# Attention stage: tensor-engine products of a chunk regrouped by tile shape, logits one chunk later, routing of up to six chunks at once

### Which function is being tuned?

```python
# attention; r, k, v, w: (4, 8, 768, 48), u: (8, 48)
for t in range(S):
    cur = einsum('bhd,bhe->bhde', u[None] * kt, vt)
    y[:, :, t] = einsum('bhd,bhde->bhe', rt, state + cur)
    state = wt[:, :, :, None] * state + einsum('bhd,bhe->bhde', kt, vt)
x = y.transpose(0, 2, 1, 3).reshape(3072, 384)
# first mixture: 8 experts, w1 (8, 384, 1024), w2 (8, 1024, 384)
logits = xn @ en.T / tau                 # rows and embeddings normalized
expert_idx = argmax(logits, axis=1)
out[mask] = gate_w[mask, None] * (relu(x[mask] @ w1[e]) @ w2[e])
# second mixture: logits = x @ w_gate, taken greedily, 384 rows an expert, same two products
```

### Which lines change?

TensorE's main loop takes a chunk's products in another order: scores, diagonal sums (and `scored`), values, update, and then everything of full shape. The logits of a chunk are formed two chunks after it in place of one, from a second buffer of `x_tr`. Jobs are of 2, 6, 6, 6, 3 and 1 chunks in place of seven of 3, one of 2 and one of 1; the four in the loop are logit copy, `choose`, `counts` and `place` of one chunk, the one with `scored`. `counts` has fewer and wider products. ScalarE takes its work in another order, GpSimd scatters two chunks in each of three chunks' time, the ring of rows has 12 slots in place of 9.

```diff
-G = 3
-JOBS = [range(t, t + G) for t in range(0, NT - G, G)] + [range(NT - G, NT - 1), range(NT - 1, NT)]
+G = C
+JOBS = [range(max(t - G, 0), t) for t in range(2, NT, C)] + [range(NT - 4, NT - 1), range(NT - 1, NT)]
+ROUTED = 3
+IN_LOOP = len(JOBS) - 2
-RB = 3
+RING = 2 * G
-AHEAD_FROM = 6 * G, 7 * G
+AHEAD_FROM = JOBS[2][-1] + 1, JOBS[3][-1] + 1
-    x_tr = sb("x_tr", [P, KD, P], F32)
+    x_tr = sb("x_tr", [P, 2, KD, P], F32)
...
@@ GpSimd @@
-        for t in range(-2, NT + G + 3):
+        for t in range(-2, JOBS[IN_LOOP][0] + ROUTED + 3):
             if t + 2 < NT:
                 decay_r(t + 2)
...
-            if t >= G + 3:
-                scatter(t - G - 3)
+            for job in JOBS[0:IN_LOOP]:
+                n = 2 * (t - job[-1] - ROUTED - 1)
+                for u in job[max(n, 0):max(n + 2, 0)]:
+                    scatter(u)
+        for u in JOBS[IN_LOOP]:
+            scatter(u)
+        bad_w = flag(pool)
+        scatter(NT - 1)
...
@@ ScalarE, main loop @@
+            if 0 <= t < NT:
+                weigh_v(t)
+                y_evac(t)
             if t >= 1:
                 x_evac(t - 1)
-            if 0 <= t < NT:
-                weigh_v(t, range(0, H // 2))
-                y_evac(t)
+            if 0 <= t < NT and t % C < C - 1:
+                carry(t)
+            elif 0 <= t < NT:
+                scored_out(t // C)
             if t + 1 < NT:
                 diag_out(t + 1)
-            if 0 <= t < NT:
-                weigh_v(t, range(H // 2, H))
             if t + 1 < NT and (t + 1) % C < C - 1:
                 k_evac(t + 1)
             elif t + 1 < NT:
                 scored_evac((t + 1) // C)
-            if 0 <= t < NT and t % C < C - 1:
-                carry(t)
-            elif 0 <= t < NT:
-                scored_out(t // C)
...
@@ VectorE, main loop @@
                 mask_scores(t + 1)
+            for j in range(IN_LOOP):
+                if t == JOBS[j][-1] + ROUTED:
+                    take_logits(j)
+                    choose(j)
             if 0 <= t < NT and t % C < C - 1:
                 add_state(t)
...
             if t == NT:
+                take_logits(LAST - 1)
                 choose(LAST - 1)
                 place(LAST - 1)
...
             for j, job in enumerate(JOBS):
-                if t == job[-1] + 1:
+                if t == job[-1] + ROUTED and j < IN_LOOP:
+                    place(j)
+                if j == LAST and t == job[-1] + 1:
                     take_logits(j)
-                if t == job[-1] + 2 and j != LAST - 1:
+                if j == LAST and t == job[-1] + 2:
                     choose(j)
...
@@ TensorE, counts(j) @@
+            pe.matmul(p_c[:, 0, :], tri[:, :], chosen[:, 0, :], start=True, stop=True)
             for g in range(size):
-                for i in range(g):
-                    pe.matmul(p_c[:, g, :], ones_bf[:, :], chosen[:, i, :], start=(i == 0), stop=False)
-                pe.matmul(p_c[:, g, :], tri[:, :], chosen[:, g, :], start=(g == 0), stop=True)
-            for g in range(size):
-                ins = pe.matmul(p_c[:, G, :], ones_bf[:, :], chosen[:, g, :], start=(g == 0), stop=(g == size - 1))
+                later = size - g
+                ins = pe.matmul(p_c[:, g + 1:size + 1, :], ones_bf[:, :],
+                                chosen[:, g, :].unsqueeze(1).broadcast_to([P, later, E]), start=(g == 0),
+                                stop=(g == size - 1), skip_group_check=True)
+            if size > 1:
+                ins = pe.matmul(p_c[:, 1:size, :], tri[:, :], chosen[:, 1:size, :], start=False, stop=True,
+                                skip_group_check=True)
...
@@ TensorE, main loop @@
             if t + 1 < NT:
                 score(t + 1)
                 diag_sums(t + 1)
-            if 0 <= t < NT and t % C < C - 1:
-                update(t)
-            elif 0 <= t < NT:
-                scored_back(t // C)
-            if 0 <= t - 1 < NT:
-                x_forward(t - 1)
-            if t + 1 < NT:
-                diag_back(t + 1)
+            if t + 1 < NT and (t + 1) % C == C - 1:
+                scored((t + 1) // C)
...
             if 0 <= t < NT:
                 values(t)
+            if 0 <= t < NT and t % C < C - 1:
+                update(t)
             if 0 <= t - 1 < NT:
-                logits(t - 1)
-            for j, job in enumerate(JOBS):
-                if t == job[-1] + 3:
-                    counts(j)
+                x_forward(t - 1)
+            if 0 <= t < NT and t % C == C - 1:
+                scored_back(t // C)
             if t + 1 < NT and (t + 1) % C < C - 1:
                 k_transposes(t + 1)
-            elif t + 1 < NT:
-                scored((t + 1) // C)
+            if t + 1 < NT:
+                diag_back(t + 1)
...
+            if 0 <= t - 2 < NT:
+                logits(t - 2)
+            for j in range(IN_LOOP):
+                if t == JOBS[j][-1] + ROUTED:
+                    counts(j)
             if 0 <= t < NT:
                 x_back(t)
+        logits(NT - 2)
         x0_transposes()
```

More of the change, by code:

```diff
@@ L98, in shared @@
                               ("tokid", [P, 1], F32), ("tok_all", [P, NT], F32), ("rank_of8", [P, E], F32),
-                              ("enT", [P, KD, E], F32), ("rows", [P, RB * G, ROW], F32), ("pos", [P, RB * G], U32), ("bad", [P, 1], I32), ("zeros", [P, ROW], F32),
+                              ("enT", [P, KD, E], F32), ("rows", [P, RING, ROW], F32), ("pos", [P, RING], U32), ("bad", [P, 1], I32), ("zeros", [P, ROW], F32),
                               ("steps", [P, E, NT], F32), ("iota_s", [P, PLANNED], F32),
@@ L116, in rows_stored @@
     for k, signal in enumerate(s_sc):
-        eng.wait_ge(signal, 16 * len(range(k, chunks, RB * G)))
+        eng.wait_ge(signal, 16 * len(range(k, chunks, G)))
 def keep_busy(pe, n, into, one):
@@ L307, in slot @@
     def slot(t):
-        return t % (RB * G)
+        return (t - JOBS[1][0]) % RING
     def group(j):
@@ L476, in scatter @@
             pool.wait_ge(s_tok, j + 1)
+            if t >= G:
+                pool.wait_ge(s_sc[t % G], 16 * (t // G))
             pool.indirect_dma_start(
@@ L479, in scatter @@
                 out_offset=bass.IndirectOffsetOnAxis(ap=pos[:, slot(t):slot(t) + 1], axis=0),
-                in_=rows[:, slot(t), :], in_offset=None).then_inc(s_sc[slot(t)], 16)
-        for t in range(-2, NT + G + 3):
+                in_=rows[:, slot(t), :], in_offset=None).then_inc(s_sc[t % G], 16)
+        for t in range(-2, JOBS[IN_LOOP][0] + ROUTED + 3):
             if t + 2 < NT:
@@ L488, in on_gpsimd @@
                 scores_of_first()
-            if t - G - 3 == NT - 1:
-                bad_w = flag(pool)
-            if t >= G + 3:
-                scatter(t - G - 3)
+            for job in JOBS[0:IN_LOOP]:
[6 more added lines that the diff above has]
+        scatter(NT - 1)
         judged(pool, "gpsimd", bad_w)
@@ L506, in check, with weigh_v @@
                            accum_out=spread[:, t:t + 1]).then_inc(s_check, 1)
-        def weigh_v(t, heads):
+        def weigh_v(t):
             q = t % VB
[L510 to L515, removed]
+            act.wait_ge(s_v[q], 16 * (t // VB + 1))
+            act.wait_ge(s_diag, t + 1)
+            if t >= 2:
+                act.wait_ge(s_x, t - 1)
+            for h in range(H):
                 ins = act.activation(diag_v[:, t % 2, h, :], v_pad[:, q, h, 0:D], ACT.Copy,
                                      scale=diag[:, t % 2, h:h + 1])
-            if H - 1 in heads:
-                ins.then_inc(s_dv, 1)
+            ins.then_inc(s_dv, 1)
         def x_evac(t):
             act.wait_ge(s_xT, t + 1)
-            if t > 0:
-                act.wait_ge(s_lg, t)
-            act.activation(x_tr[:, :, :], p_x[:, 0:KD, :], ACT.Copy).then_inc(s_xTev, 1)
+            if t > 1:
+                act.wait_ge(s_lg, t - 1)
+            act.activation(x_tr[:, t % 2, :, :], p_x[:, 0:KD, :], ACT.Copy).then_inc(s_xTev, 1)
         def y_evac(t):
@@ L578, in tokens @@
             for t in JOBS[j]:
-                if t >= RB * G:
-                    act.wait_ge(s_sc[slot(t)], 16 * (t // (RB * G)))
+                if t >= RING:
+                    act.wait_ge(s_sc[t % G], 16 * (t // G - 1))
             act.activation(rows[:, group(j), COL_TOKEN], tok_all[:, JOBS[j][0]:JOBS[j][-1] + 1], ACT.Copy
@@ L711, in take_x @@
             dve.wait_ge(s_dv, t + 1)
-            if t >= RB * G:
-                dve.wait_ge(s_sc[slot(t)], 16 * (t // (RB * G)))
+            if t >= RING:
+                dve.wait_ge(s_sc[t % G], 16 * (t // G - 1))
             dve.tensor_tensor(rows[:, slot(t), 0:HD].rearrange("p (a h d) -> p a h d", a=PR, h=2),
@@ L757, in place @@
             step(dve.tensor_tensor(slot_pick[:, 0:size, :], slot_of[:, 0:size, :], chosen[:, 0:size, :], ALU.mult))
-            step(dve.tensor_tensor(base[:, :], p_c[:, G, :], base[:, :], ALU.add))
```

(16 more changed lines are left out.)

### Where does the old version spend its time?

How to read it: one execution, slowest core, us unless ns; L and a number is a source line. 1 busy time by engine, 2 the same in 40 slices (tenths; PEclk the granted TensorE clock), 3 DMA queues, 4 the chain that set the end, 5 groups by cost and what they waited for, 6 DMA issues and landing times.

```text
span 809.1 us, 17313 instructions
## 1 busy us (share of the span) xinstructions
PE 777.6 (96%) x6023; PEld 565.3 (70%) x6024; DVE 437.3 (54%) x1194; ACT 322.4 (40%) x818; POOL 142.4 (18%) x151
## 2 busy tenths in 40 slices
PE   7999999999999999999999983999999999999997
PEld 6777777867777888777888763866565665666664
DVE  7889898956323333332323338766857676774000
ACT  3878787873444433444433440011121212112120
POOL 5113333322000000000000000104142231403101
PEclk8999999999999999999999995999999999999999
DMA  8869899816676566576565530532415051527100
GB/s 289 291 224 347 326 351 329 297 46 209 222 270 216 195 215 230 189 259 235 201 239 182 190 113 1 185 113 104 169 47 180 35 196 31 194 89 282 50 20 32
DMA packets 68851, 149.63 MB, mean 185 GB/s; under 512 B 4969, under 2 KB 37105, under 8 KB 68785
## 3 DMA queue, kind: packets, MB, share of 16 engines
q1 hardware_dynamic: 53952, 114.03, 40.1%
q0 software_dynamic: 6912, 23.75, 8.6%
q10 hardware_dynamic: 7920, 10.99, 4.2%
HBM read 130.06 MB, written 18.69 MB: 184 GB/s over the span
## 4 chain that ended last, share of the span: by engine, by line
PE 70%; issue 14%; DMA 7%; DVE 4%; ACT 3%; POOL 2%; SPq 0%; DVEq 0%; POOLq 0%; ACTq 0%
PE p_o L1492 18%; PE p_h L1481 17%; PE p_gh L1963 7%; PE p_go L1993 7%; DMA out<-o_row,table 4%; PE p_y L843 3%; PE p_y L839 3%; PE p_g L818 2%; PE p_route L871 2%; POOL g_in L1665 1%; PE p_kb L898 1%; PE p_turn L1459 1%; PE p_u L885 1%; PE p_x L826 1%; PE p_search L1917 1%
## 5 line engine op out<-in xcount | busy, mean ns | idle before, releaser
L1492 PE MATMUL p_o<-w2s,hid_t 128*128 (+1 forms) x432 | 151.1, 493 | 0.8 <-ACT hid_t L1363 0.8
L1481 PEld LDWEIGHTS p_h<-x_t,w1s 128*128 128x128 f32 x1248 | 143.4, 192 | 7.2
L1481 PE MATMUL p_h<-x_t,w1s 128*128 128x128 f32 x1248 | 143.6, 275 | 0.0
L1993 PE MATMUL p_go<-w2s,g_hid 128*128 128x384 f32 x384 | 131.5, 489 | 0.0
L1963 PE MATMUL p_gh<-g_t,w1s 128*128 128x384 f32 x366 | 126.4, 495 | 0.0
L1492 PEld LDWEIGHTS p_o<-w2s,hid_t 128*128 128x128 f32 x432 | 78.1, 191 | 46.2 <-issue 0.9
L1993 PEld LDWEIGHTS p_go<-w2s,g_hid 128*128 128x128 f32 x384 | 70.5, 190 | 42.3
L1963 PEld LDWEIGHTS p_gh<-g_t,w1s 128*128 128x128 f32 x366 | 66.8, 190 | 43.7 <-issue 6.1
L1363 ACT ACTIVATE hid_t<-p_h 128x512 f32<-128x512 f32 x52 | 30.9, 597 | 153.2 <-PE p_h L1481 148.0
L1704 ACT ACTIVATE g_hid<-p_gh 128x384 f32<-128x384 f32 x64 | 31.4, 490 | 110.2 <-PE p_gh L1963 106.3
L1417 DVE TENSOR_SCALAR col<-col 128x1 f32<-128x1 f32 x27 | 4.2, 154 | 130.2 <-ACT ex L1367 130.2
(11 more groups left out here) (271 smaller groups left out, 1037.6 us busy)
## 6 DMA issues: line engine op xcount, KB each, us to landing
w1s<-in_w SPq DMA_DIRECT2D x28, 1536.0 KB, 6.6
kr_t<-in_kr_t SPq DMA_DIRECT2D x24, 512.0 KB, 5.8
w2t<-in_w_t SPq DMA_DIRECT2D x16, 768.0 KB, 7.5
w1s<-in_w1b SPq DMA_DIRECT2D x8, 1536.0 KB, 6.4
w2s<-in_w2b SPq DMA_DIRECT2D x8, 1536.0 KB, 10.1
w2s<-in_w POOLq DMA_DIRECT2D x12, 768.0 KB, 6.5
w_pad<-in_w_t SPq DMA_DIRECT2D x24, 256.0 KB, 5.9
v_pad<-in_v_pad SPq DMA_DIRECT2D x24, 256.0 KB, 7.6
```

Source lines behind the costliest of these rows:

```text
L1481: ins = pe.matmul(p_h[g][:, m, :], w1s[:, q, a, f:f + P], x_t[:, q, a, :], start=(a == 0), stop=(a == KD - 1))
L1492: ins = pe.matmul(p_o[:, :], hid_t[:, m, :], w2s[:, bass.ds(half, 1), m, :].rearrange("p o n -> p (o n)"), start=(m == 0), stop=(m == KF - 1))
L1993: ins = pe.matmul(p_o[n % 2][:, :], hid[:, m, i * P:(i + 1) * P], w2s[:, p % 2, m, 0:HD], start=(m == 0), stop=(m == KF - 1))
```

### How fast was the old version?

| | |
|---|---|
| time before, median of 3 runs | 812.57 us |
| the profiled execution's own time | 810.86 us |
| its span in the profile | 809.1 us |
| granted TensorE clock, mean | 0.981 |
| busy over the span: PE, DVE, ACT, POOL | 777.6, 437.3, 322.4, 142.4 us |
| attention, first and last score product (L818) | 9.5 and 168.0 us |

### What was predicted before the run?

TensorE was taken as the bound, busy 58.7 of 60 us where the change acts. From 812.6 us, 9.5 us of gaps and counts came off and 2.0 us of losses went on: 805.1 us, 8 times in 10 between 801 and 811.

### What happened to the run time?

Run time went down by 1.1%.

| | before | after |
|---|---|---|
| median | 812.22 us (5 runs) | 802.01 us (5 runs, 801.82 to 805.59) |
| ratio, 95% interval | | 0.9885 [0.9854, 0.9915] |
| profiled execution, its span | 810.86, 809.1 us | 801.89, 800.0 us |
| scores of chunk 1 start | 17.96 us | 14.66 us |
| scores of chunk 23 start | 167.10 us | 154.21 us |

By the ratio the kernel is 1.15% faster; the two medians lie 10.2 us apart (1.26%). One of the five runs of before took 2717 us and counts as a disturbed execution. The two profiled executions differ by 9.1 us of span, and the table says where: 3.3 us by the second scores, 9.6 us more by the last, 0.6 us more up to the end of the attention (13.45 us in all); then the start of the first expert layer gives 3.9 us back, and the 600 us behind it differ by 0.5 us.

What follows compares the result with a forecast made beforehand.

Steps and rivals of the forecast that it cites:

- The count of gaps: TensorE's main loop: 13 gaps fewer in six chunks at 0.17 us, 2.2 us; 8.9 us in the four sequences.
- VectorE close behind: VectorE, busy 28.7 and 27.3 us of 30, would become the bound, but about 6 us of job steps leave the loop.
- The term that the forecast's sum had for the routing: TensorE's counts of four jobs in place of seven: perhaps 0.6 us saved.
- stalls at the ends of sequences: Update behind values shortens the way to the next values, and bunched routing holds VectorE 2.3 us: 1.5 us lost.
- the end of the loop: After the main loop: the last logits and one scatter more cost 0.5 us.
- gaps and counts: TensorE's path: 8.9 us from fewer shape-change gaps plus perhaps 0.6 us from fewer counts, a ceiling of about 9.5 us.
- The way to slower: Attention loop: every chunk waits some 0.3 us for carried state or scaled k beyond the gaps' gain, 7 us, near 819.

### Why was the prediction right?

**The forecast was 805.1 us, 0.9% faster, with a range of 801 to 811 us; measured were 802.01 us, 1.15% faster by the ratio of the runs.** The main cause is the one it named: TensorE sets the pace of the attention, and grouping its products by tile shape takes idle time between them away. With two changes of shape put back into the changed kernel, and the same products, an ordinary chunk went from 6.04 to 6.34 us and the kernel from 802.0 to 805.2 us. With the whole order of the products put back, and all the rest of the change left in, it took 808.4 us, and a sequence of six chunks 40.2 us in place of 38.0 us (41.3 us before). The Trainium skill, in TensorEngine Tiling (Array Packing), Key Properties, says that changing the tiling mode drains TensorE; the traces fit this, with 0.15 us a change on the mean of the two that were put back. They do not show the drain itself, and not every change has an idle load: full-shape products directly behind the update have none.

**The count of gaps.** The forecast counted 13 idle weight loads less in six chunks, at 0.17 us each, 2.2 us. The order alone was worth 2.2 us for six chunks in the run that put it back. But each gap was worth 0.15, not 0.17 us, so some of the 2.2 us is something else that the old order brings: an ordinary chunk was 0.45 us longer there, of which two gaps are 0.30 us. The rest was not isolated; by the start times 0.11 us of it stands at the transposes of k, which the next group follows after 0.55 in place of 0.44 us. That the count came out exactly is therefore in part luck. The gaps it named are not quite those that went either: in an ordinary chunk one idle load of the four disappeared, the one before the logits, while the one before the update moved to the group that now stands there.

**VectorE close behind.** The forecast said that VectorE would become the bound if the routing were not taken less often at the same time, about 6 us of steps. This was the most important side remark, and it was stronger than it stood: with jobs of three chunks put back into the changed kernel it took 809.8 us, and TensorE waited for the scaled k. Six chunks took 40.7 us. So the parts do not add up. Taken for six chunks against the 41.3 us of before, the new order with short jobs saves 0.6 us, the long jobs with the old order 1.1 us, and both together 3.3 us. The shorter TensorE paid here only with the lighter routing. The run put each short job into a single chunk, where before had it spread over three, so bunching may be part of the cost; that was not tested apart. The term that the forecast's sum had for the routing, 0.6 us for fewer counts on TensorE, holds nothing for the waits for VectorE that go with it.

**The later logits** were not priced in the forecast. They are needed: with the logits one chunk after their chunk, in the same five groups, TensorE waited for ScalarE's copy of x, an ordinary chunk took 6.34 us and the kernel 806.1 us.

**What the forecast did not see: the start, 3.3 us.** In the new order the transposes of k stand before a transpose that waits for ScalarE, also ahead of the first chunk. In before TensorE idled 1.85 us there, from 11.0 us, and its granted clock was 0.50 from about 11.2 (an estimate) to 18 us. With that order alone changed in the kernel before, the clock stayed at 1.00, the second scores came at 14.6 in place of 18.0 us and the time fell from 811.2 to 809.2 us. About 0.5 us of the 3.3 us lies ahead of the first scores, whose load landed sooner in the trace of after (9.03 for 9.49 us), and is not the order's. Whether the clock was saved by the order or by that load was not tested.

**What is given back.** The forecast took off 1.5 us for stalls at the ends of sequences and 0.5 us for the end of the loop. At the ends of sequences nothing was lost: once a sequence TensorE waited 0.3 to 0.6 us for the scaled k, 1.7 us in all, as much as in before (1.7 us in three waits). From the last scores to the end of the attention 0.6 us was gained, not lost. There was instead one stall of 1.1 us: jobs of six hold their ring slots longer, ScalarE waited 1.9 us to write the tokens of chunks 14 to 19 until an earlier scatter had landed, TensorE then waited 0.98 us for ScalarE's copy of x, and that chunk took 7.16 us where its neighbours take 6.04. With the logits and the jobs a chunk earlier this stall was gone. The trace of after has it in one line of the waits:

```profile
ACT rows L587 <- DMA sorted_rows<-rows,pos: 1.9, 1, 1.9
```

The larger part, 3.9 us, went behind the attention, where the forecast had put nothing. TensorE reaches the second expert slot 15.1 us sooner, but the chain over the last scatters, the plan and the row numbers, which releases the rows of slot 2, only 12.7 us sooner; ScalarE's program has the load of these rows ahead of its next work for TensorE, which waits 3.16 us there in place of 0.77 us. So the 1.5 MB of weights for slot 3, which follow TensorE, are issued 1.8 us before the 198 KB of rows instead of 0.6 us behind them, and the rows take 7.3 us to land in place of 4.2 us. The late release is worth 2.4 us and the slow landing 3.1 us at slot 2, against a lead that had grown by 1.6 us on the way. With the weights held until the rows had landed, the rows took 3.5 us and the kernel 800.2 us, 1.85 us less. That matches the Trainium skill, DMA: Bandwidth & Descriptors, in Issuing engines are not separate DMA queues: copies issued from different engines run on the same 16 DMA engines and interleave.

**The sum.** Forecast: 9.5 us of gaps and counts less 2 us for stalls and the end of the loop, 7.5 us. In the traces: 9.6 us from the second to the last scores, 3.3 us at the start, 0.6 us at the end, less 3.9 us behind the attention and 0.5 us in the rest, which makes 9.1 us. Two terms that the forecast did not have, the 3.3 us gained at the start and the 4.4 us lost behind the attention, nearly cancel: that part of the hit is luck.

**The way to slower**, 819 us, in which state and scaled k no longer arrive in time, did not happen: the wait for the scaled k was at most 0.8 us, and the carried state ended one wait of TensorE, 0.2 us at 162.85 us. With the jobs of three chunks put back the waits for the scaled k reached 1.3 us, and still the kernel was no slower than before.

### What carries over to other kernels?

Where TensorE is the bound with small tiles, list its products of one loop turn by tile shape and count the changes; most show as an idle weight load in the list of waits, not all do, and moving a product a turn later with a second buffer was a fair price for one less here. Before taking time from the bound engine look at the next one: here VectorE was busy 28 of 30 us, and five groups with short jobs of routing were worth 0.6 us for six chunks instead of 3.3. When a stage ends sooner, check which transfers are released by which engine behind it: a large load can slip ahead of a small one that the chain needs.

### What did the runs show of the hardware?

The length of one idle stretch did not decide the granted clock. In the kernel before it fell to 0.50 at the start, about 0.2 us (an estimate from the mean clocks of short stretches) into a wait of 1.85 us (behind 2.09 us idle before the first scores) and stayed there up to 18 us. In the changed kernel it stayed at 1.00 through a wait of 1.27 us at the same place (1.02 us idle before the first scores). In the kernel with jobs of three chunks it fell to 0.57, for 60 to 64 us, behind a wait of 1.30 us in the middle of the attention, and did not fall behind two like it, of 1.30 us before 101.97 us and 1.33 us before 142.70 us, where the profile has 1.00. In the changed kernel it fell also behind the 3.16 us wait of the first expert layer: the granted clock was 0.58 from 190 to 194 us and eight products took 4.57 us in place of 2.87 us. That cost nothing there, since the product behind them waited 1.63 us more for its rows. With the rows landed early, in the kernel that held the weights back, the same products took 4.56 us and were what the next slot waited for.

A change of tile shape cost 0.15 us of TensorE's pace, at a granted clock of 1.00. The idle weight load that goes with it was 0.17 to 0.20 us, stood before the full-shape products where they followed the values, and was missing where they followed the update.
